# Feed-forward stage of a three-stage kernel: down products taken group by group, five groups behind the up products

## The diff under test

A new function `down_all(n)` takes one group n for all three token tiles: nine matmuls, three into each of the banks 4, 5 and 6. It is issued after up group n + 5, for the groups of the steps 0 to 13; steps 14 and 15 keep `down`. VectorE adds the three banks of a step to `y` in one row. The pieces of the next quarter's weights are split at groups 8 to 15 of a quarter. GpSimd subtracts for the last low half of x one group later, and TensorE waits for it only ahead of the last contraction tile of up group 8.

```diff
--- before.py
+++ after.py
@@ -394,7 +394,7 @@
 
 
         BLANKS = [0, 24, 57, NROUTED]
-        PIECE_AT = [M4 + 2 + 5 * p_ // 4 for p_ in range(8)]
+        PIECE_AT = [2 * M4 + p_ for p_ in range(8)]
 
         def turn_bank(j):
 
@@ -476,6 +476,7 @@
         LATE_SCATTERS = {1: (), 2: (0, 1), 3: (2,), 4: (3,), 5: (4,), 6: (5,), 7: tuple(range(6, NSLOT_TILES))}
 
         NPSUM = NSTEP * M4
+        DOWN_LAG = M4 + 1
 
         def seed_of(n):
 
@@ -693,13 +694,16 @@
                 pool.wait_ge(x_sum, p + 1)
                 pool.tensor_tensor(o_hi[:, :], o_hi[:, :], rb[:, :], ALU.mult).then_inc(x_norm, 1)
 
-            def split_x(p):
+            def split_hi(p):
 
                 pool.wait_ge(x_norm, p + 1)
                 if p == NPAIR - 2:
                     for o in range(2):
                         pool.wait_ge(s_op[1][o], 96 * (NPAIR // 2))
                 pool.tensor_copy(xh[p // KD][:, p % KD, :], o_hi[:, :]).then_inc(x_hi, 1)
+
+            def split_lo(p):
+
                 pool.wait_ge(x_hi, p + 1)
                 pool.tensor_tensor(xl[p // KD][:, p % KD, :], o_hi[:, :], xh[p // KD][:, p % KD, :].bitcast(F32), ALU.subtract).then_inc(x_lo, 1)
 
@@ -711,7 +715,8 @@
 
                 join_x(p)
                 norm_x(p)
-                split_x(p)
+                split_hi(p)
+                split_lo(p)
 
             for p in range(NPAIR):
                 if p >= 2:
@@ -745,7 +750,9 @@
                 if n == 3:
                     norm_x(NPAIR - 1)
                 if n == 4:
-                    split_x(NPAIR - 1)
+                    split_hi(NPAIR - 1)
+                if n == 5:
+                    split_lo(NPAIR - 1)
                 if n == 8:
                     ids = y[:, :, DM + 1:ROW].bitcast(I32).rearrange("p (b t) o -> p b (t o)", b=B)
                     pool.iota(ids, pattern=[[S, B], [1, NT]], base=0, channel_multiplier=NT).then_inc(ids_done, 1)
@@ -1104,10 +1111,11 @@
             for n in range(NSTEP * M4):
                 s, m = n // M4, n % M4
                 powers(n)
+                if s >= 2 and m == DOWN_LAG % M4 - 1:
+                    for t in range(3):
+                        y_add(s - 2, t)
                 if n >= 1:
                     quotient(n - 1)
-                if m < 3 and s >= 2:
-                    y_add(s - 2, m)
             quotient(NSTEP * M4 - 1)
 
             chain = [0]
@@ -1395,6 +1403,8 @@
                 cols = slice(half * HALF, (half + 1) * HALF)
                 for kt in range(KD):
                     f = slice(m * P, (m + 1) * P)
+                    if n == 2 * M4 and kt == KD - 1:
+                        pe.wait_ge(x_lo, NPAIR)
                     pe.matmul(bank, wh[:, kt, f], xh[bb][:, kt, cols], start=(kt == 0), stop=False)
                     pe.matmul(bank, wh[:, kt, f], xl[bb][:, kt, cols], start=False, stop=False)
                     mm = pe.matmul(bank, wl[:, kt, f], xh[bb][:, kt, cols], start=False, stop=(kt == KD - 1))
@@ -1417,6 +1427,23 @@
                 if part.stop == M4:
                     mm.then_inc(y_ready, 1)
 
+            def down_all(n):
+
+                s, m = n // M4, n % M4
+                qq = s // 4
+                if n % (4 * M4) == 0:
+                    pe.wait_ge(w_lo, 8 * (qq + 1))
+                pe.wait_ge(gl_done, n + 1)
+                for t in range(3):
+                    if s >= 1 and m == 0:
+                        pe.wait_ge(y_added, 3 * (s - 1) + t + 1)
+                    rows = slice(t * P, (t + 1) * P)
+                    pe.matmul(ps[:, 4 + t, :], gh[s % 2][:, m, rows], woh[qq % 2][:, m, :], start=(m == 0), stop=False)
+                    pe.matmul(ps[:, 4 + t, :], gh[s % 2][:, m, rows], wol[qq % 2][:, m, :], start=False, stop=False)
+                    mm = pe.matmul(ps[:, 4 + t, :], gl[s % 2][:, m, rows], woh[qq % 2][:, m, :], start=False, stop=(m == M4 - 1))
+                    if m == M4 - 1:
+                        mm.then_inc(y_ready, 1)
+
             def turn_y(j):
 
                 pe.wait_ge(y_added, CT * (NSTEP - NCHUNKS) + j + 1)
@@ -1455,13 +1482,12 @@
 
                     pe.wait_ge(x_lo, NPAIR // 2)
                 if s == 2:
-                    pe.wait_ge(x_lo, NPAIR)
+                    pe.wait_ge(x_lo, NPAIR - 1)
                 for m in range(M4):
                     up(s, m)
-                    if s >= 2 and m < 2:
-                        down(s - 2, m + 1)
-                if s >= 1:
-                    down(s - 1, 0)
+                    if 0 <= s * M4 + m - DOWN_LAG < (NSTEP - 2) * M4:
+                        down_all(s * M4 + m - DOWN_LAG)
+            down(NSTEP - 2, 0)
 
             pe.wait_ge(s_wgate, 16)
             first, second = slice(0, M4 // 2), slice(M4 // 2, M4)
```

## What the kernel has to compute

```python
def _attn_ref(q, k, v, proj):                    # 2 x 8 heads, 768 tokens, head size 64
    q_bits, k_bits = (q @ proj > 0), (k @ proj > 0)          # 6 bits: a bucket
    mask = q_bucket[..., :, None] == k_bucket[..., None, :]
    scores = np.where(mask, scale * q @ k.T, -1e9)
    attn = softmax(scores)
    return attn @ v

def _moe_ref(x, w_in, w_out, a, b):              # 1536 x 512, d_ff = 2048
    h = x @ w_in
    h2 = h * h
    h3 = h2 * h
    P = a[0] + a[1] * h + a[2] * h2 + a[3] * h3
    Q = 1.0 + np.abs(b[0]) * np.abs(h) + np.abs(b[1]) * h2
    g = P / (Q + 1e-06)
    return g @ w_out

def _moe2_ref(x, w_gate, w1, w2):                # 8 experts, 512 -> 1024 -> 512
    expert_idx = np.argmax(x @ w_gate, axis=1)   # one expert for each token
    for e in range(E):
        ye = np.maximum(x[mask] @ w1[e], 0.0) @ w2[e]
        out[mask] = gate_w[mask, None] * ye
    return out

def reference(**kwargs):
    return _moe2_ref(_moe_ref(_attn_ref(...), ...), ...)
```

## Where the time went without the edit

| | |
|---|---|
| median of 3 runs | 840.25 us (838.45 to 841.73) |
| profiled execution, own time | 838.99 us |
| its span | 837.1 us |
| mean granted TensorE clock | 0.975 |
| TensorE busy over the span | 778.8 us (93%) |
| VectorE, ScalarE, GpSimd busy | 564.3, 488.8, 455.0 us |
| 290 to 310 us, TensorE busy | 3.55, 4.43, 2.38, 4.67 us of each 5 us |
| 440 to 460 us, busy: TensorE, VectorE, ScalarE, GpSimd | 20.00, 16.73, 17.23, 15.41 us |

### Profiler output for the unedited kernel

How to read it: one execution, slowest core, us unless ns; L and a number is a source line. 1 busy time by engine, 2 the same in 40 slices (tenths; PEclk the granted TensorE clock), 3 DMA queues, 4 the chain that set the end, 5 groups by cost and what they waited for, 6 DMA issues and landing times.

```text
span 837.1 us, 13297 instructions
## 1 busy us (share of the span) xinstructions
PE 778.8 (93%) x4246; PEld 689.3 (82%) x4246; DVE 564.3 (67%) x962; ACT 488.8 (58%) x971; POOL 455.0 (54%) x402
## 2 busy tenths in 40 slices
PE   3599999999999889999999999995899999999995
PEld 3489899898898779999999999885788888888883
DVE  3278788788898588787878787885444454454441
ACT  2277788788799798878778777764123224223000
POOL 2231643652645497557657644425895669756700
PEclk9599999999999999999999999997899999999998
DMA  7698878878662590690493004055752627461200
GB/s 167 132 207 191 181 169 190 185 171 203 135 194 62 167 308 1 223 295 0 154 353 126 1 20 182 1 189 189 227 193 73 239 94 245 141 226 26 83 14 19
DMA packets 72387, 125.01 MB, mean 149 GB/s; under 512 B 33438, under 2 KB 36094, under 8 KB 68224
## 3 DMA queue, kind: packets, MB, share of 16 engines
q1 hardware_dynamic: 64816, 92.28, 41.6%
q10 hardware_dynamic: 5024, 25.56, 9.0%
q0 software_dynamic: 2480, 6.31, 2.0%
HBM read 60.26 MB, written 34.24 MB: 113 GB/s over the span
## 4 chain that ended last, share of the span: by engine, by line
PE 85%; ACT 4%; DVE 3%; POOL 2%; issue 2%; DMA 2%; SPq 1%; ACTq 0%; POOLq 0%
PE ps L1326 7%; PE ps L1415 5%; PE ps L1416 5%; PE ps L1414 5%; PE ps L1400 5%; PE ps L1398 5%; PE ps L1399 5%; PE ps L1560 4%; PE ps L1584 4%; PE ps L1586 4%; PE ps L1585 4%; PE ps L1561 4%; PE ps L1562 4%; PE ps L1316 4%; PE ps L1317 4%; PE ps L1338 4%
## 5 line engine op out<-in xcount | busy, mean ns | idle before, releaser
L763 POOL TENSOR_TENSOR split<-wraw,split 128x512 f32 (+1 forms) x112 | 140.3, 1289 | 53.6 <-ACT split L909 50.7
L909 ACT ACTIVATE split<-wraw 128x512 f32 (+1 forms) x128 | 68.8, 617 | 141.3 <-PE ps L1562 65.9
L1057 DVE TENSOR_TENSOR ptl<-ps,pth 128x512 fp32r<-128x512 f32 x144 | 98.7, 685 | 36.0 <-ACT pth L847 34.0
L740 POOL TENSOR_TENSOR hw<-hw,ha 128x384 f32<-128x384 f32 x64 | 65.2, 1018 | 75.8 <-ACT hw L921 75.8
L847 ACT ACTIVATE pth<-ps 128x512 fp32r<-128x512 f32 x144 | 86.6, 602 | 31.4 <-PE ps L1326 31.2
L1037 DVE TENSOR_REDUCE negmax<-ps 128x1 f32<-128x768 f32 x96 | 91.0, 948 | 14.8 <-PE ps L1317 14.8
L1326 PE MATMUL ps<-cst,pr 128*128 128x128 f32 x576 | 88.5, 274 | 1.1 <-ACT pr L838 1.1
L838 ACT ACTIVATE pr<-ps,negmax 128x768 f32<-128x768 f32 x96 | 86.8, 904 | 3.2 <-DVE negmax L1037 3.2
L1398 PE MATMUL ps<-xh,wih 128*128 128x384 f32 x256 | 86.3, 337 | 2.0 <-DVE hp L1091 2.0
L1400 PE MATMUL ps<-xh,wil 128*128 128x384 f32 x256 | 86.1, 336 | 0.0
L1399 PE MATMUL ps<-xl,wih 128*128 128x384 f32 x256 | 85.8, 335 | 0.0
(11 more groups left out here) (195 smaller groups left out, 1981.2 us busy)
## 6 DMA issues: line engine op xcount, KB each, us to landing
routed<-blank SPq DMA_DIRECT2D x33, 771.0 KB, 14.8
wraw<-in_moe_w ACTq DMA_DIRECT2D x24, 1024.0 KB, 5.5
wraw<-in_moe_w SPq DMA_DIRECT2D x8, 1024.0 KB, 5.7
operand<-qk_hi SPq DMA_DIRECT2D x16, 384.0 KB, 4.5
operand<-qk_lo SPq DMA_DIRECT2D x32, 192.0 KB, 4.2
operand<-qk_hi SPq DMA_DIRECT2D x32, 192.0 KB, 4.5
operand<-mask SPq DMA_DIRECT2D x16, 384.0 KB, 4.7
xg<-routed SPq DMA_DIRECT2D x19, 256.0 KB
```

Source lines behind the costliest of these rows:

```text
L763: pool.tensor_tensor(split_piece(E_LO[x], ring, k), wraw[:, x, i, :], split_piece(E_HI[x], ring, k).bitcast(F32), ALU.subtract).then_inc(e ...
L1057: dve.tensor_tensor(ptl[:, at:at + CW], ps[:, 4 + c % 2, :], pth[:, at:at + CW].bitcast(F32), ALU.subtract).then_inc(ptl_done, 1)
```

## A guess before measuring

TensorE was taken to set the feed-forward's pace, so only its idle time could be won: -3.7 us at the start, +0.9 at the end, at most +0.3 for switches, sum -2.5: 837.8 us, range 834.0 to 841.5.

## Measured

The edit hardly moved the run time (-0.46%).

| | kernel before | with the change |
|---|---|---|
| median of 7 runs | 840.09 us (838.45 to 841.73) | 835.76 us (835.72 to 837.27) |
| profiled execution, own time | 838.99 us | 836.09 us |
| its span | 837.1 us | 834.2 us |
| mean granted TensorE clock | 0.975 | 0.973 |
| TensorE busy | 778.8 us | 779.0 us |

The ratio of the times is 0.9954, with a 95% interval of 0.9942 to 0.9965: 3.9 us less, between 2.9 and 4.9. TensorE's busy time is the same to 0.2 us, so by these sums what went is idle time. The kernel before was run again beside the experiments and took 839.10 us beside the first four and 838.88 us beside the last two; the ratio of each experiment is to the one that ran beside it.

The account below looks back on a forecast made before the run.

Parts of the forecast that it names:

- The gain at the start: Start of feed-forward: waits for up banks and group 3 fall from 4.9 us to 1.2 us, -3.7 us.
- The postponed subtraction: Early feed-forward: each later down product finds its group ready; only up group 8's last quarter waits; no size given.
- The margin of the additions: VectorE's three additions into y in one row: next down group's bank is free about half a microsecond early.
- The slower outcome: Additions into y: no margin, half a microsecond of wait in 13 steps, +6.5 us, 844 us; slower by over 0.5%: 0.1.
- The loss at the end: End of feed-forward: first transpose of y waits about 1.1 us for VectorE instead of 0.27, +0.9 us.
- The cost of switching between up and down: Every feed-forward step: one more switch between up and down products, at most +0.3 us in all.

Follow-up runs that it names:

- the first four: Old order with lighter GpSimd work, 836.01 us; the change with the same, 836.69; group order alone, 837.51; postponed subtraction and later weight pieces in old order, 836.22.
- the last two: The change with the subtraction back at group 4, 836.20 us; the change with seven groups between up and down instead of five, 836.14 us.

## Looking back

### Why the change gained 3.9 us, and where the prediction of 2.5 us was off

**The main cause.** In the feed-forward TensorE sets the pace, and it stood still there almost only in the first 25 us: 2.0 us for free up banks and 2.9 us for the low half of group 3, which the first down product wanted after eight up groups and which GpSimd delivered behind the last pair of heads. With the change 1.0 us is left of these 4.9. From the first up product to the first transpose of `y` the traces show 3.4 us less (260.8 to 257.4); the whole time fell by 3.9 us (2.9 to 4.9). With that work of GpSimd made lighter in the old order the same stretch took 258.1 us, and the wait for group 3 fell from 2.9 to 0.3 us; made lighter in the new order, it took 257.3 us, so nothing of the wait was left there. Neither half of the change makes the gain by itself: the new order alone took 259.2 us for the stretch, and the postponed subtraction with the later weight pieces, in the old order, took 259.0 us.

**The gain at the start, forecast as 3.7 us: the right waits, priced too low.** The listed waits fell by 3.9 us (4.9 to 1.0). So the way to it was right, that the first down product wants only group 0 and comes after six up groups, which also takes away two of the three waits for an up bank. But the forecast took a wait to cost its listed idle time, and by the start times of the matmuls these places cost 6.05 us before and 1.42 with the change (0.18 of it at the first reuse of the down banks): a gain of 4.6 us. An up bank listed as 0.96 us of waiting, for one, puts 1.30 and 0.28 us between starts that are otherwise 0.17 us apart.

**The postponed subtraction, taken as a detail: under-rated.** The forecast said that each later down group finds its operands ready, and gave the postponed subtraction and the later weight pieces no term of their own. Ready operands are not all that a down group wants; it wants free banks too, and the forecast did not see that the place of the subtraction decides when they are free. With the group order alone TensorE waited 1.8 us for VectorE's first copies to `y`, and the kernel gained 1.3 us instead of 3.9 (ratio 0.9985, 0.9974 to 0.9996). With only the subtraction put back to its early place that wait was 1.1 us. The chain is one of engines that are not the bottleneck: GpSimd's 1.85 us subtraction in front of a product, ScalarE idle for 1.53 us, VectorE late with the bank. The Trainium skill (GPSIMD Engine Reference, section Elementwise — side-by-side cycle accounting) puts an element at about 2.6 cycles on GpSimd against one on VectorE; here GpSimd took 1.01 us for 384 columns and 1.84 us for 768, 2.2 ns a column, and VectorE's operations on two operands 0.55 us for 384 and 0.68 us for 512, 1.0 ns a column. In time and not in cycles the ratio is a little over two, the same way as on the page.

**The margin of the additions, forecast as half a microsecond in each step: there, and larger.** In the kernel with the change, VectorE's row of three additions and the first matmul into the freed bank in a step of the middle:

```profile
442.78 1.88 DVE L1089 TENSOR_TENSOR y<-ps,y 128x512 f32<-128x512 f32 x3
...
444.55 0.39 PE L1441 MATMUL ps<-woh,gh 128*128 128x512 f32 x1
```

The first addition takes 0.68 us and ends at 443.46, 1.1 us before that matmul. At the first reuse of the banks there was no margin: VectorE's first copy, begun at 309.68 us, ends at 310.36 if it takes the same 0.68 us, and the matmul starts at 310.50. That is 0.14 us behind the copy, as in the kernels with the group order alone and with the subtraction at its early place, which list a wait there (0.15), and 0.27 us behind the matmul before it, where 0.17 is usual. So TensorE lost 0.1 us even with the change, too little to be listed. The slower outcome, 844 us, needed the margin to fail in all 13 steps; it failed in this one alone, by 0.1 us, and by 1.8 us without the postponed subtraction and the later weight pieces. That these went along with the order was no reckoning of the forecast: here it was lucky.

**The loss at the end, forecast as 0.9 us: too large.** The first transpose of `y` waits 0.61 us instead of 0.27, and it starts 1.00 us behind the last down matmul instead of 0.65: a loss of 0.35 us. ScalarE did run at its own pace over the last groups, 3.01 us each, as forecast. But a wait of 1.1 us comes out only if the time from its start on the last group to VectorE's end stays what it was, and it shrank, because an addition into `y` used to stand in that gap:

```profile
539.49 0.68 DVE L1082 TENSOR_TENSOR y<-ps,y 128x512 f32<-128x512 f32 x1
540.09 0.55 DVE L1089 TENSOR_TENSOR hp<-ps,hp 128x384 f32<-128x384 f32 x1
540.67 0.61 DVE L1091 SCALAR_TENSOR_TENSOR hp<-hp,coef,ps 128x384 f32<-128x384 f32 x1
```

These are lines of the kernel before. There the gap was 541.28 less 538.03, 3.25 us; with the change it is 537.19 less 534.53, 2.66 us, as the additions of that step are now made in one row behind the squares of its first group, from 526.51 us on. The next wait, for the first transposed tile, grew from 0.5 to 0.8 us, which the forecast left out.

**The cost of switching between up and down, forecast as at most 0.3 us: too small.** The new order takes 0.07 us more a step where nothing waits: from the first matmul of up group 16 to that of up group 48 it took 133.97 us against 133.44 us, and over the whole stretch it adds up to 0.9 us. Whether the switches between up and down products cost it or the three banks in turn was not tested.

So the terms measured 4.6 us at the start, less 0.35 at the end and less 0.9 for the order: 3.4 us, where the forecast added up to 2.5. Its errors at the end (0.55 too much) and in the switching (0.6 too little) cancel by luck, and the 0.9 us that are left are the price of the waits at the start. The other 0.5 us of the measured 3.9 are not in this stretch and were not traced to a cause; they are within what the interval leaves open, and the kernel before alone differed by 1.0 us from one set of runs to the next (840.09 and 839.10 us).

### What to carry to other kernels

When the bottleneck engine idles only at the start of a stage, ask which single product its first dependent step wants last: taking the work group by group lets that step begin with the first group instead of the fourth. Then look at what the step needs beside its operands, here a free bank, and follow the work of the idle engines back from there: a long instruction moved by one place on GpSimd was worth 1.1 us on TensorE. To size a wait that will come later, walk the other engine's instructions in their new order; a gap read from the old trace may hold work that the change moves away. And price a wait by the start times around it, and an order by a stretch without waits: two traces whose listed waits and remainders add up neatly hid here that the new order costs 0.9 us.

### What the runs showed of the hardware

The stretch behind the feed-forward, transposes and expert choice with much waiting, took 42.9 to 46.0 us in the eight profiled executions. The clock takes part in that: it is not at its full level there, and not the same in all of them. Busy time and granted clock of TensorE in two stretches of 5 us (window, sum, busy of PE, PEld, DVE, ACT, POOL, granted clock, DMA share, GB/s), kernel before:

```profile
565.00:570.00 5.00, 5.00 (x43) 4.88 (x42) 2.48 (x12) 1.36 (x4) 2.07 (x3) 1.00 0.81 253
570.00:575.00 5.00, 3.78 (x29) 3.63 (x28) 3.41 (x21) 2.54 (x6) 2.72 (x3) 0.88 0.44 171
```

with the change:

```profile
565.00:570.00 5.00, 4.63 (x33) 4.50 (x33) 2.45 (x14) 1.31 (x3) 2.67 (x3) 0.73 0.51 199
570.00:575.00 5.00, 2.60 (x16) 2.38 (x16) 3.10 (x19) 4.12 (x9) 3.04 (x5) 0.50 0.41 160
```

TensorE has just gone over from down products to short transposes and logits, and the clock falls from 2.4 to 1.2 GHz, later or earlier in that work. With the change the last logits of this phase ran at the low clock:

```profile
568.54 1.87 PE L1466 MATMUL ps<-wg,yt 128*128 128x8 f32 x8 [0.37 <-ACT yt L902]
```

Before, they took 1.06 us:

```profile
571.53 1.06 PE L1439 MATMUL ps<-wg,yt 128*128 128x8 f32 x8
```

How early it falls does not follow the order of the matmuls: with the change but the subtraction at its early place, the granted clock of 565 to 570 us was 0.93 and the stretch took 43.5 us; with the change and GpSimd's work for the last pair of heads made lighter it was 0.50, and the stretch took 46.0 us. These two kernels differ only at the start of the feed-forward. The Trainium skill (TensorE: Matmul & The Clock Gate, section What's actually happening) says of the rise to the full clock that its point varies from run to run of the same kernel. The seven runs of the kernel with the change agree as far as a mean can show it: their mean granted clock was 0.969 to 0.975, lowest in the slowest run (837.27 us). At the low clock (granted 0.50) the matmuls of the first expert product start 0.43 us apart (588.38 to 588.81 us, kernel before) and at the full clock (granted 1.00) 0.23 us (592.05 to 592.28 us). The same page (section Wait — 56ns, not 53.3ns?) gives 426.7 ns and 215.7 ns for 512 columns: the first agrees, the second is a little under the trace.
